# An xLSTM-style attention and two dense layers on one core: the order of the opening, padded q and k rows, and an earlier release at the layer change

**Profiler page.** One profiled execution on the slowest core, in us unless ns is written; L12 is line 12 of the kernel. 1 busy time (PEld: TensorE's weight loads), 2 busy tenths in 40 slices (PEclk: granted clock), 3 DMA queues, 4 the chain that ended last, 5 costly groups with the idle time before them and its releaser, 6 DMA issues.

```text
span 412.5 us, 10076 instructions
## 1 busy us (share of the span) xinstructions
PE 406.8 (99%) x3883; PEld 385.9 (94%) x3883; DVE 259.5 (63%) x534; ACT 278.0 (67%) x481; POOL 163.0 (40%) x130
## 2 busy tenths in 40 slices
PE   8998999999999999999999999999999999999997
PEld 5798999999999999999999999999989988998896
DVE  6687877695687759536366667866564465455460
ACT  5987557246426624622475798979779778887991
POOL 4478605223330422332078046550452254155243
PEclk9999999999999999999999999999999999999999
DMA  6994710440170049000422400000000000010001
GB/s 210 291 306 134 166 50 3 114 154 0 52 188 25 1 112 289 15 3 2 143 75 66 119 10 2 2 32 2 0 33 1 2 0 0 2 64 2 1 2 64
DMA packets 15827, 28.21 MB, mean 68 GB/s; under 512 B 2544, under 2 KB 8432, under 8 KB 15792
## 3 DMA queue, kind: packets, MB, share of 16 engines
q1 hardware_dynamic: 15404, 26.74, 21.9%
q10 hardware_dynamic: 388, 0.99, 0.7%
HBM read 25.73 MB, written 2.00 MB: 67 GB/s over the span
## 4 chain that ended last, share of the span: by engine, by line
PE 86%; ACT 6%; issue 3%; DVE 2%; POOL 1%; DMA 1%; ACTq 0%; DVEq 0%; POOLq 0%
PE bank L1240 41%; PE bank L1248 27%; PE bank L1493 10%; PE bank L1168 2%; PE bank L1183 2%; PE bank L1199 1%; ACT decay L546 1%; POOL act_lo L507 1%; PE bank L1209 1%; DMA qs<-q_t 1%; PE bank L1215 1%; PE bank L1469 1%; ACT soft L710 1%; ACT act_hi L725 0%; DVE top L807 0%
## 5 line engine op out<-in xcount | busy, mean ns | idle before, releaser
L507 POOL TENSOR_TENSOR act_lo<-hid,act_hi 128x512 fp32r<-128x512 f32 x48 | 66.0, 1407 | 96.4 <-ACT act_hi L725 96.4
L1240 PE MATMUL bank<-x_lo,wi_hi 128*128 128x256 f32 x330 | 88.6, 283 | 0.0
L1248 PE MATMUL bank<-wo_hi,act_hi 128*128 128x320 f32 x256 | 79.6, 311 | 1.0 <-DVE act_lo L231 1.0
L1248 PE MATMUL bank<-wo_hi,act_lo 128*128 128x320 f32 x256 | 79.1, 309 | 0.0
L1248 PE MATMUL bank<-wo_lo,act_hi 128*128 128x320 f32 x256 | 79.1, 309 | 0.0
L231 POOL TENSOR_TENSOR act_lo<-act,act_hi 128x512 fp32r<-128x512 f32 x28 | 36.2, 1293 | 102.7 <-ACT act_hi L573 102.7
L1240 PE MATMUL bank<-x_hi,wi_hi 128*128 128x256 f32 x220 | 64.5, 293 | 0.0
L1240 PEld LDWEIGHTS bank<-x_lo,wi_hi 128*128 128x128 f32 x330 | 63.1, 191 | 0.0
L1240 PE MATMUL bank<-x_hi,wi_lo 128*128 128x256 f32 x220 | 62.2, 283 | 0.0
L918 DVE TENSOR_TENSOR act<-bank,act 128x512 f32<-128x512 f32 x48 | 33.1, 690 | 44.0 <-ACT act L567 43.4
L567 ACT ACTIVATE act<-bank 128x512 f32<-128x512 f32 x48 | 28.7, 597 | 41.4 <-PE bank L1240 39.1
(11 more groups left out here) (154 smaller groups left out, 934.1 us busy)
## 6 DMA issues: line engine op xcount, KB each, us to landing
stage<-w_out SPq DMA_DIRECT2D x8, 640.0 KB, 4.6
decay<-neg_top_rows SPq DMA_DIRECT2D x8, 512.0 KB, 3.7
stage<-w_in SPq DMA_DIRECT2D x6, 512.0 KB, 6.9
ks<-k_t SPq DMA_DIRECT2D x12, 160.0 KB
kt<-k_tok SPq DMA_DIRECT2D x6, 320.0 KB, 6.9
out<-out_sb SPq DMA_DIRECT2D x12, 160.0 KB, 1.9
v<-v_tok SPq DMA_DIRECT2D x5, 328.0 KB, 6.3
qs<-q_t SPq DMA_DIRECT2D x10, 160.0 KB
```

The source lines that it names most:

```text
L507: pool.tensor_tensor(act2_lo[:, half, p, :], hid[:, p, :], act2_hi[:, half, p, :], ALU.subtract).then_inc(low2, 1)
L1240: last = pe.matmul(dst, w, x, start=(n == 0), stop=(n == len(parts) - 1))
L1248: last = pe.matmul(dst[b][:, 0:DM], a[:, t], w[:, j, :], start=(first and n == 0), stop=(last_tile and n == 2))
```

**Starting point.**

- median of 3 runs: 415.99 us (414.3 to 416.36)
- profiled execution: 414.31 us, span 412.5 us
- TensorE busy (products / weight loads): 406.8 / 385.9 us
- VectorE, ScalarE, GpSimd busy: 259.5, 278.0, 163.0 us
- granted TensorE clock in all 40 slices: 9 (90% or more)
- packets under 512 B / under 2 KB / in all: 2544 / 8432 / 15827

**Task.**

```python
for t in range(S):                       # S = 768, D = 40, 16 (batch, head) pairs
    m_new = np.maximum(f_gate[:, :, t] + m, i_gate[:, :, t])
    f_stab = np.exp(f_gate[:, :, t] + m - m_new)
    i_stab = np.exp(i_gate[:, :, t] - m_new)
    m = m_new
    C = f_stab[:, :, None, None] * C + i_stab[:, :, None, None] * np.einsum('bhd,bhe->bhde', vt, kt)
    n = f_stab[:, :, None] * n + i_stab[:, :, None] * kt
    nq = np.einsum('bhd,bhd->bh', n, qt)[:, :, None]
    y[:, :, t] = sigmoid(o_gate[:, :, t]) * np.einsum('bhde,bhe->bhd', C, qt) / np.maximum(np.abs(nq), 1.0)
x = y.transpose(0, 2, 1, 3).reshape(B * S, H * D)      # 1536 x 320
h = x @ w_in1;  x = (h - tanh(h)) @ w_out1
h = x @ w_in2;  out = (h * tanh(log(1 + exp(h)))) @ w_out2
```

**Modification.** Eight things are done. (1) The weight units of the first layer are numbered in another order: inward, inward, outward, inward, outward, inward, outward, outward, in place of inward and outward by turns; GpSimd makes the low part of unit 1 and VectorE that of unit 2. (2) The rows of q and k by feature are padded on the host from 40 to 48 with zeros, and 48 are loaded. (3) Chunk 1's q and k are loaded ahead of weight unit 2. (4) ScalarE takes the third quarter of chunk 0's weights before the first, makes x's high part before each half of unit 0's, and makes group 0's second and third high parts before unit 4's. (5) VectorE splits chunk 1's maxima behind the first mix, scans chunk 2 behind the first state copies, and makes group 0's second and third low parts before the last two weighings of chunk 1. (6) TensorE takes the second half of chunk 0's scores before it turns the gates. (7) Two single filler products between those steps are dropped. (8) At the layer change VectorE's copies into `hid` wait for the first layer's last high part and not for its last outward product.

```diff
--- before.py
+++ after.py
@@ -13,7 +13,8 @@
 
 
 def build(nc, q_t, k_t, k_tok, v_tok, o_tok, gate_i, gate_f, w_in1, w_out1, w_in2, w_out2, out):
-    CH, _, D, HP, L = q_t.shape
+    CH, _, DR, HP, L = q_t.shape
+    D = k_tok.shape[3]
     NH = 2 * HP
     DM, DF = w_in1.shape
     NB = 2
@@ -22,6 +23,7 @@
     E = D + 1
     ODD = 64
     R = ODD + D
+    RR = ODD + DR
     QH = 4
     NQ = NH // QH
     G = CH
@@ -40,7 +42,8 @@
     LAG = 2
     H_BANKS = 2
     SLOTS = 5
-    POOL_UNITS = (0, 2, 3, 4, 5, 6, 7, 8, 9, 10, 11, 14, 15)
+    POOL_UNITS = (0, 1, 3, 4, 5, 6, 7, 8, 9, 10, 11, 14, 15)
+    IN_UNITS, OUT_UNITS = (0, 1, 3, 5), (2, 4, 6, 7)
     assert L == P and REM == 64 and HB * E <= 512 and QH * L == 512 and 2 * GT == 512
 
 
@@ -86,8 +89,8 @@
     wo1_lo = place("wo1_lo", [P, FT, DM], F32R)
     mix_at = at[0]
     decay = place("decay", [P, NH, L], F32)
-    qs = place("qs", [R, HP, L], F32)
-    ks = place("ks", [R, HP, L], F32)
+    qs = place("qs", [RR, HP, L], F32)
+    ks = place("ks", [RR, HP, L], F32)
     flat = nc.dram_tensor("neg_top_rows", (NH, L), F32).ap()
     v1 = place("v1", [P, NH, E], F32)
     kt = place("kt", [P, NH, D], F32)
@@ -231,6 +234,12 @@
         eng.tensor_tensor(act_lo[:, p % RING, :], act[:, p % RING, :], act_hi[:, p % RING, :],
                           ALU.subtract).then_inc(last_low if p == NP - 1 else lows, 1)
 
+    def part_of(n):
+
+        if n < 8:
+            return n in IN_UNITS, (IN_UNITS if n in IN_UNITS else OUT_UNITS).index(n)
+        return n % 8 < WU, n % WU
+
     def weight_unit(n):
 
         slot = slot_of(n)
@@ -238,7 +247,7 @@
         w_in, w_out = (w_in1, w_out1) if second == 0 else (w_in2, w_out2)
         whi, wlo = (wi1_hi, wi1_lo) if second == 0 else (wi2_hi, wi2_lo)
         vhi, vlo = (wo1_hi, wo1_lo) if second == 0 else (wo2_hi, wo2_lo)
-        inward, u = (n % 2 == 0, n // 2) if second == 0 else (n < WU, n % WU)
+        inward, u = part_of(n + 8 * second)
         if inward:
             c = slice(u * 512, (u + 1) * 512)
             raw = wi2_raw[:, :, c] if slot is None else stage[:, slot, :].rearrange("p (t n) -> p t n", t=3)
@@ -294,7 +303,7 @@
         if whole:
             eng.wait_ge(w_high, n + 1)
         _, raw, hi, lo = weight_unit(n)
-        inward = n % 8 % 2 == 0 if n < 8 else n % 8 < WU
+        inward = part_of(n)[0]
         for half in halves:
             part = (slice(None), slice(None), slice(256 * half, 256 * half + 256)) if inward else \
                 (slice(None), slice(2 * half, 2 * half + 2))
@@ -319,7 +328,7 @@
                 sp.wait_ge(sums, 2 * c)
             for dst, src in ((ks, k_t), (qs, q_t)):
                 for odd in range(2):
-                    sp.dma_start(dst[odd * ODD:odd * ODD + D, :, :],
+                    sp.dma_start(dst[odd * ODD:odd * ODD + DR, :, :],
                                  src[bass.ds(c, 1), odd].rearrange("a d h t -> (a d) h t")).then_inc(qk_in, 16)
 
         def load_values(c):
@@ -371,15 +380,15 @@
         for dst, src in ((gi, gate_i), (gf, gate_f)):
             sp.dma_start(dst[:, 0:2, :], src[0:2].rearrange("a h t -> h a t")).then_inc(gates0_in, 16)
         for odd in range(2):
-            sp.dma_start(ks[odd * ODD:odd * ODD + D, :, :],
+            sp.dma_start(ks[odd * ODD:odd * ODD + DR, :, :],
                          k_t[bass.ds(0, 1), odd].rearrange("a d h t -> (a d) h t")).then_inc(qk_in, 16)
         sp.wait_ge(scanned, 1)
         load_keys(0)
         load_weights(sp, 0)
         load_weights(sp, 1)
         gate_loads(2, 0)
+        loads_qk(1, True)
         load_weights(sp, 2)
-        loads_qk(1, True)
         load_weights(sp, 3)
         loads_tok(1)
         for n in range(4, 6):
@@ -478,7 +487,7 @@
         pool.wait_ge(first_high, 1)
         split_low(pool, 0, (0,), False)
         split_low(pool, 0, (1,))
-        split_low(pool, 2)
+        split_low(pool, 1)
         weigh_keys(1, False)
         split_low(pool, 3)
         split_low(pool, 4)
@@ -598,9 +607,9 @@
             tanh(0, 1)
             tanh(0, 2)
             split_high(act_, 3)
-            split_high(act_, 4)
             high_part(0, 1)
             high_part(0, 2)
+            split_high(act_, 4)
             output_gate(1)
             tanh(0, 3)
             split_high(act_, 5)
@@ -654,22 +663,22 @@
         act_.activation(spark[:, :], filler[:, 0:1], ACT.Exp).then_inc(act_link, 1)
         act_.wait_ge(qs_clear, 1)
         for odd in range(2):
-            act_.dma_start(qs[odd * ODD:odd * ODD + D, :, :],
+            act_.dma_start(qs[odd * ODD:odd * ODD + DR, :, :],
                            q_t[bass.ds(0, 1), odd].rearrange("a d h t -> (a d) h t")).then_inc(qk_in, 16)
         act_.sem_inc(kept, 1)
         gate_exponentials(0)
         act_.dma_start(v1[:, :, :], v_tok[bass.ds(0, 1)].rearrange("a t h d -> (a t) h d")).then_inc(v_in, 16)
         act_.dma_start(og[:, :, :], o_tok[bass.ds(0, 1)].rearrange("a t h d -> (a t) h d")).then_inc(og_in, 16)
         weights_from_rows(0, 1)
+        weights_from_rows(0, 2)
         weights_of(0, 0)
-        weights_from_rows(0, 2)
         weights_from_rows(0, 3)
         gate_exponentials(1, 1)
         output_gate(0, NB)
         act_.wait_ge(c_dve, 1)
         for b in range(NB):
+            x_high(y_turned, acc, b, b + 1, y_high)
             split_high(act_, 0, b)
-            x_high(y_turned, acc, b, b + 1, y_high)
         weights_from_rows(1, 1)
         split_high(act_, 1)
         split_high(act_, 2)
@@ -844,9 +853,9 @@
                                                 ALU.add, ALU.min)
             last.then_inc(exponents, 1 if turned is None else 2 * NQ)
 
-        def weigh_scores(c, q, banks=score):
-
-            dve.wait_ge(weights, NQ * c + q // 2 * 2 + 2)
+        def weigh_scores(c, q, banks=score, needs=None):
+
+            dve.wait_ge(weights, NQ * c + q // 2 * 2 + 2 if needs is None else needs)
             dve.wait_ge(scores, 2 * c + q // 2 + 1)
             d = decay[:, HB * (q // 2) + q % 2:HB * (q // 2 + 1):2, :]
             dve.tensor_tensor(d, banks[q % 2][:, :].rearrange("p (h t) -> p h t", h=QH), d,
@@ -951,22 +960,23 @@
         scan_sums(1, 1, 1)
         exponents_of(0, 0, spread_banks[0][0])
         scan_maxima(1, 1)
-        weigh_scores(0, 0)
-        weigh_scores(0, 1)
+        weigh_scores(0, 0, score, 3)
+        weigh_scores(0, 1, score, 3)
         dve.wait_ge(a_turned, 2)
-        split_top(1)
         gate_columns(0, True)
         weigh_scores(0, 2, acc)
         weigh_scores(0, 3, acc)
         dve.tensor_copy(cols[:, 0:NH], inter[:, 2 * P:2 * P + NH]).then_inc(a_cols, 1)
         for b in range(NB):
             mix(0, b, True)
+        split_top(1)
         for b in range(NB):
             x_low(acc, b, y_high, b + 1, x_ready)
         for b in range(NB):
             update_state(0, b, True)
+        scan_gates(2, 0)
         gate_columns(1, False, 1)
-        split_low(dve, 1)
+        split_low(dve, 2)
         before_loop = links[0]
 
         def first_group():
@@ -976,13 +986,12 @@
             weigh_scores(1, 1)
             low_part(dve, 0, 0)
             residue(0, 1)
-            scan_gates(2, 0)
             residue(0, 2)
+            low_part(dve, 0, 1)
+            low_part(dve, 0, 2)
             weigh_scores(1, 2)
             weigh_scores(1, 3)
-            low_part(dve, 0, 1)
             mix(1, 0, False)
-            low_part(dve, 0, 2)
             residue(0, 3)
             low_part(dve, 0, 3)
             residue(0, 4)
@@ -1089,7 +1098,7 @@
         split_low(dve, 13)
         gather(1)
         clips(0, True)
-        dve.wait_ge(outs, RING + NP * G)
+        dve.wait_ge(highs, NP * G)
         for p in range(PU):
             copy_out(p)
         products(0)
@@ -1180,7 +1189,7 @@
             pe.wait_ge(state_ready, 2 * c - 1 + b)
             for n in range(BP):
                 for t in TOKEN_HALVES if first else TOKEN_QUARTERS:
-                    pe.matmul(inter[t, 2 * n * E:2 * (n + 1) * E], qs[:, BP * b + n, t], state[:, BP * b + n, :],
+                    pe.matmul(inter[t, 2 * n * E:2 * (n + 1) * E], qs[0:R, BP * b + n, t], state[:, BP * b + n, :],
                               start=True, stop=True)
 
         def sum_chunk(c, b, part, first, halves=True):
@@ -1277,7 +1286,7 @@
                 if p == 0:
                     pe.wait_ge(x_ready, 2 * g + 2)
                 if first:
-                    wait_split(pe, p - p % 2, p % 2)
+                    wait_split(pe, IN_UNITS[p // 2], p % 2)
                 pe.wait_ge(residues, NP * g + p + 1)
                 if first and p == 1:
                     pe.wait_ge(weights, NQ + 1)
@@ -1292,7 +1301,7 @@
                     if first:
                         pe.wait_ge(weights, 2 * NQ)
                 if first:
-                    wait_split(pe, p - p % 2 + 1, p % 2)
+                    wait_split(pe, OUT_UNITS[p // 2], p % 2)
                 wait_low(pe, g, p)
```

(11 more changed lines are left out.)

**Outcome.** New time over old: 1.0062, so slower.

| | before | after |
|---|---|---|
| median | 414.38 us (7 runs) | 417.59 us (7 runs) |
| profiled execution | 414.31 us | 417.11 us |
| its span | 412.5 us | 415.3 us |
| ratio, 95% interval | | 1.0062 [1.0043, 1.0081] |

The change made the kernel 0.62% slower, with an interval that lies clear of 1. Some executions of most versions, the kernel before too, take 7 to 8 us longer (three such profiles show groups of 16 score products of the opening at 2.08 us in place of 1.16); the ratios leave them out, except in experiments 2 and 3, and a median does not.

What follows compares the result with a forecast made beforehand. TensorE, busy 406.8 of 412.5 us, was taken to set the time. The terms 1.05 + 0.3 + 0.2 + 0.2 - 0.4 = 1.35 us took 415.99 to 414.6 us, range 412.7 to 416.3 us.

Steps and rivals of the forecast that it cites:

- the sum's last term: Third inward tile: a new wait, with the first outward unit split on VectorE ahead of the first residue, costs 0.4 us.
- 1.05 us by the moves in group 0: First group: unit 4's split behind both high parts and chunk 2's scan behind the first state copies remove about 1.05 us.
- 0.2 us at the layer change: Layer change: TensorE's 0.2 us stall for the copies goes, as the new wait on highs releases them earlier.
- 0.3 us in the opening: Opening: another quarter fills ScalarE's idle 0.64 us before the first exponential; VectorE's sums hide about half, leaving 0.3 us.
- 0.2 us of waiting for q: Waits for q: 0.20 us goes if 48 rows land earlier than 40, which costs a fifth more bytes.
- The strongest way to the other side: Outward unit lands late behind chunk 1's q and k; first tanh, residue and low part move 2 to 3 us: 417.5 us.

Runs made afterwards that it cites:

- experiments 2 and 3: 2: changed kernel, VectorE's split of unit 2 behind the first residue, ratio 1.0102; 3: changed kernel, 12 filler products before the third inward tile, 417.81 us, ratio 1.0109.

**Why the prediction was wrong.**

It said 0.3% faster; the kernel became 0.62% slower, 417.59 against 414.38 us. (The sum started from 415.99 us, the median of three runs of the kernel before; seven gave 414.38.) The main cause: the new order of the weight units gives VectorE the split of unit 2 in the very stretch in which GpSimd splits unit 1. VectorE's two halves took 3.75 us there; with GpSimd held back until they were done, and nothing else altered, they took 1.56 us. The first residue (VectorE's h - tanh(h)) of the first dense group stands behind them and moved from 22.36 to 26.02 us. With only the owners of the two units put back, the kernel took 414.74 us, ratio to the kernel before 0.999 [0.997, 1.0009]: the whole loss was gone. Holding GpSimd back did not give the time back (416.97 us, ratio 1.0054 [1.0023, 1.0085]), since TensorE then waited 1.7 us for unit 1; so the loss belongs to the pair, this order of units and these owners.

The step that failed was the sum's last term, 0.4 us for "a new wait at the third inward tile". Place and cause were named, a split on VectorE ahead of the first residue, but it was priced without GpSimd's split in the same stretch. The wait measured 2.75 us. The residue's 3.66 us are 2.19 for the longer split, 1.37 because ScalarE makes the high part of a second inward unit ahead of the outward one, 0.47 for a later table load, less 0.37 for a gap that closed. The rows that the prediction read held a price: it named the scan at 1.70 us and the one-column sum at 1.34 us, and in the opening of the same trace, where GpSimd was idle, the same two took 0.47 and 0.15 us (from 7.87 and 8.38). They were slow because GpSimd was splitting a unit from 28.30 to 31.48, and the change put a larger operation beside another such split.

The sum also counted TensorE's stalls one by one, while a common start had moved. In thirteen profiles of this study's kernels, the span less the start of the first residue lies between 389.3 and 390.1 us, while that start itself goes from 22.36 to 30.35 (the one with the split behind the residue, which moved the stall past it, is left out: 391.0). For the change it reads: 3.66 us later, 0.85 us less behind it, together 2.8 us of span.

Point by point:

- *1.05 us by the moves in group 0.* The wait went. Together with the 0.2 us at the layer change it may be most of the 0.85 us that the changed kernel has less behind the first residue. These moves alone, on the kernel before, gave 0.9988 [0.9951, 1.0026], with 390.0 us behind the residue in place of 390.1. TensorE then waited 0.8 us for chunk 1's q and k and lost 0.23 us between 50 and 60 us, where a low part of VectorE took 2.08 us beside another GpSimd split. In a profile of these moves with that low part on GpSimd and an opening 7.5 us later, TensorE did not wait for q and k, and 389.4 us lay behind the residue.
- *0.2 us at the layer change.* The wait for `hid` is gone from the list, and TensorE is busy for all of 240 to 260 us, against 19.78 us before. The term was right in size; no run tried it alone.
- *0.3 us in the opening.* It came and was lost again. The first inward product began at 16.64 us in place of 16.91, though the first scores began later. But half a weight split (0.84 us on ScalarE) now stood behind the second y and ahead of the exponential table load, which began at 17.34 in place of 16.87, and the first residue follows from that. The prediction named this half split; its 0.4 us were put down to the new wait. With the half splits moved back (owners put back too) the table load began 0.13 us ahead of the first inward product in place of 0.70 us behind it.
- *0.2 us of waiting for q.* It did not come. TensorE waited 0.32 us for q in place of 0.20, and the first scores began at 7.12 us in place of 6.54. How much of that is the padding stays open: with 40 rows the first scores began at 6.82 us in one kernel and at 7.45 in another.
- *The strongest way to the other side,* 417.5 us, had the right time by luck: the first residue did move by 3.7 us, but it wanted the outward unit to land late behind q and k. With the old order of these loads put back the kernel took 418.21 us, and the residue stood as late against the opening as before.
- *The clock.* It was no term of the prediction. After the 2.75 us the granted clock was 0.50 for about 3 us, and two tiles took 1.9 us more than at 1.00. With filler products in the stall the clock stayed at 1.00, and the span was still the first residue plus 389.3 us, as in the changed kernel: the low clock cost nothing here, since TensorE would have waited instead.

**What to carry to other kernels.**

When work changes hands between VectorE and GpSimd, lay their new timelines over each other before adding up: an elementwise operation of 0.7 us with two operands in SBUF took up to 2.4 us beside a GpSimd one. Price it by the GpSimd operation that is running when it starts: add what is left of that one. What counts is what stands behind it. Where a row of the kernel before is longer than the same operation elsewhere in the trace, ask first what GpSimd did then. Look for the one event whose start the span follows, here the first residue, and price a change by how it moves that; a stall taken away further on is often filled by the next. A TensorE that loses its clock in a stall costs nothing of its own if it would only have come sooner to the next wait.

**What the runs showed of the hardware.**

- VectorE's split of a unit (1280 elements, two halves) took 1.56 us without GpSimd and 3.75 to 3.92 us beside a GpSimd split. A low part (512 elements) took 0.68 us and 2.08 us. The residue, which reads a PSUM bank, took 0.67 to 0.69 us in all 48 instances of each profile, also in the kernel before, where GpSimd was splitting (21.92 to 25.59). The Trainium skill, "SBUF — State Buffer", section "Who interferes with whom", states this: a VectorE instruction with two SBUF inputs contends with a GpSimd instruction that reads SBUF, and one with at most one SBUF input, outside the 2-port perf modes, does not. The trace agrees, 1.56 against 3.75 us.
- The price is what is left of the running GpSimd operation. In 107 places of the fourteen profiles a low part of VectorE starts with 0.1 us or more left of a GpSimd operation that began at least 0.4 us before it; each one ends 0.54 to 0.57 us after that operation does, so it takes from 0.67 to 2.34 us. GpSimd waits likewise: its half that began at 23.03, beside VectorE's first, took 2.39 us in place of 1.84. In the kernel before, a low part that began only 0.04 us behind a GpSimd half (33.35 and 33.31) went first: it took 0.67 us and the GpSimd half 2.44.
- Small operations stand as long: `top_parts` of 16x128 went from 0.20 and 0.28 us to 1.07 and 1.79 us. The first of the two has a single SBUF input and waited all the same (GpSimd's half ended at 16.51, it at 16.59); in which mode it ran no trace shows.
- While the first q and k of 40 rows load, the DMA engines' share is 0.52 to 0.70, with 48 rows 0.96 to 1.06. The Trainium skill, "DMA: Bandwidth & Descriptors", section "Why a DMA increments its semaphore by 16 and not by 1", says that a transfer is spread over the largest number of engines up to 16 that divides the slowest dimension of both its sides. By that rule it is 10 for 40 rows and 16 for 48. The shares agree with it. No gain in time was measured from it.
- A table of the first residue and the span:

| kernel | first residue, us | span, us | difference |
|---|---|---|---|
| before | 22.36 | 412.5 | 390.1 |
| before, moves in group 0 | 22.87 | 412.9 | 390.0 |
| changed | 26.02 | 415.3 | 389.3 |
| changed, filler in the stall | 26.95 | 416.2 | 389.3 |
| changed, old order of loads | 26.66 | 416.5 | 389.8 |
| changed, GpSimd held | 24.20 | 414.0 | 389.8 |
| changed, owners put back | 23.49 | 412.8 | 389.3 |
| the same, 40 rows | 23.88 | 413.4 | 389.5 |
| the same, half splits early | 23.02 | 412.5 | 389.5 |
| the same, both | 24.46 | 414.0 | 389.5 |
| half splits early, low part on GpSimd | 22.45 | 412.2 | 389.7 |
| the same kernel, late opening | 29.86 | 419.5 | 389.6 |
| before, moves in group 0, low part on GpSimd, late opening | 30.35 | 419.7 | 389.4 |
| changed, split behind the residue, late opening | 29.09 | 420.1 | 391.0 |
